# Sliding-window attention in front of two feed-forward stages: from 24 steps of 96 queries to 18 steps of 128

**Profiler page.** How to read it: one execution, slowest core, us unless ns; L and a number is a source line. 1 busy time by engine, 2 the same in 40 slices (tenths; PEclk the granted TensorE clock), 3 DMA queues, 4 the chain that set the end, 5 groups by cost and what they waited for, 6 DMA issues and landing times. The chain is left out here.

```text
span 1007.8 us, 17738 instructions
## 1 busy us (share of the span) xinstructions
PE 992.0 (98%) x6176; PEld 877.2 (87%) x6176; DVE 575.2 (57%) x1189; ACT 445.8 (44%) x1091; POOL 354.9 (35%) x349
## 2 busy tenths in 40 slices
PE   7999999999999999999999999999999999999998
PEld 5878898888889889889888888999898989999896
DVE  4888766576576576576676754434344444424322
ACT  5989665453454544534547333333132323323111
POOL 2656786222222222222231355143241425133241
PEclk9999999999999999999999999999999999999999
DMA  9787356000000000005006154434353533434130
GB/s 203 178 177 170 74 138 227 33 2 1 31 1 31 0 1 31 1 0 186 14 12 231 55 187 137 144 108 143 130 176 113 177 130 109 142 125 154 41 110 30
DMA packets 101252, 99.60 MB, mean 99 GB/s; under 512 B 72707, under 2 KB 73187, under 8 KB 101184
## 3 DMA queue, kind: packets, MB, share of 16 engines
q1 hardware_dynamic: 86352, 66.38, 22.2%
q0 software_dynamic: 10000, 31.15, 10.0%
q10 hardware_dynamic: 4832, 1.18, 0.7%
HBM read 80.61 MB, written 20.07 MB: 100 GB/s over the span
## 5 line engine op out<-in xcount | busy, mean ns | idle before, releaser
L1807 POOL TENSOR_TENSOR g_lo<-gate,g_hi 128x384 fp32r<-128x384 f32 x95 | 98.0, 1031 | 278.3 <-ACT g_hi L1099 278.3
L1159 ACT ACTIVATE uh_hi<-ps 128x306 fp32r<-128x306 f32 (+1 forms) x112 | 47.8, 426 | 274.1 <-PE ps L155 270.3
L154 PE MATMUL ps<-ux_lo,w_hi 128*128 128x306 f32 (+1 forms) x448 | 136.5, 305 | 0.0
L155 PE MATMUL ps<-ux_hi,w_hi 128*128 128x306 f32 (+1 forms) x448 | 136.0, 304 | 0.0
L153 PE MATMUL ps<-ux_hi,w_lo 128*128 128x306 f32 (+1 forms) x448 | 135.8, 303 | 0.1
L153 PE MATMUL ps<-x_hi,w_lo 128*128 128x384 f32 x384 | 133.6, 348 | 0.1
L1543 DVE SCALAR_TENSOR_TENSOR uh_lo<-ps,uh_hi 128x306 fp32r<-128x306 f32 (+1 forms) x112 | 53.3, 476 | 136.3 <-ACT uh_hi L1159 127.8
L155 PE MATMUL ps<-x_hi,w_hi 128*128 128x384 f32 x384 | 129.3, 337 | 0.0
L154 PE MATMUL ps<-x_lo,w_hi 128*128 128x384 f32 x384 | 129.2, 337 | 0.0
L153 PE MATMUL ps<-w_hi,g_lo 128*128 128x512 f32 x288 | 114.0, 396 | 0.5 <-DVE g_lo L1504 0.5
L155 PE MATMUL ps<-w_hi,g_hi 128*128 128x512 f32 x288 | 114.0, 396 | 0.0
(11 more groups left out here) (230 smaller groups left out, 2033.3 us busy)
## 6 DMA issues: line engine op xcount, KB each, us to landing
xT<-in_w SPq DMA_DIRECT2D x32, 1024.0 KB, 9.2
out<-table SPq DMA_DIRECT2D x18, 256.0 KB, 3.9
y_rows<-y_sb SPq DMA_DIRECT2D x6, 768.0 KB, 3.5
y_sb<-in_w_out SPq DMA_DIRECT2D x16, 256.0 KB, 3.4
q_raw<-in_q SPq DMA_DIRECT2D x40, 96.0 KB, 3.2
k_raw<-in_k SPq DMA_DIRECT2D x30, 96.0 KB, 2.8
w_raw<-in_w_in SPq DMA_DIRECT2D x4, 512.0 KB, 5.0
v_near<-in_v SPq DMA_DIRECT2D x8, 256.0 KB, 3.7
```

Source lines behind the costliest of these rows:

```text
L154: nc.tensor.matmul(psum, s_hi, m_lo, start=False, stop=False)
L155: return nc.tensor.matmul(psum, s_hi, m_hi, start=False, stop=stop)
L1159: nc.scalar.activation(u_h[0][:, f, piece_at[piece]], psH[:, f % 2, 0:PIECE[piece]], ACT.Relu).then_inc(u_hhi, 1)
L1807: nc.gpsimd.tensor_tensor(g2[1][:, f % 2, :], gate[:, f % 2, :], g2[0][:, f % 2, :], ALU.subtract).then_inc(glo_done, 1)
```

**Timings so far.**

| what | value |
|---|---|
| time, median of 3 runs | 1010.17 us (1008.53 to 1010.84) |
| span of the profiled execution | 1007.8 us |
| TensorE busy in the span | 992.0 us (98%) |
| VectorE, ScalarE, GpSimd busy | 575.2, 445.8, 354.9 us |
| DMA in the whole span | 101252 packets, 99.60 MB |

**Computes.**

```python
scores = scale * q @ k.T                       # scale = 1 / sqrt(64)
rel = pos[:, None] - pos[None, :]
mask_plain = (rel >= 0) & (rel < 32)                       # heads 0 to 3
mask_dil = (rel >= 0) & (rel < 128) & (rel % 4 == 0)       # heads 4 to 7
attn = exp(where(mask, scores, -1e9) - max)
attn = attn / (sum(attn) + 1e-9)
x = (attn @ v), heads side by side             # 2304 x 512
h = x @ w_in; x = (h * cos(h)) @ w_out         # 512 -> 2048 -> 512
noisy = x @ w_gate + log1p(exp(x @ w_noise)) * noise
top-2 experts of 8 by noisy, softmax of the two
out = sum over the two of weight * relu(x @ w1[e]) @ w2[e]   # 512 -> 1024 -> 512
```

**Modification.** The attention stage alone changes. A step now has 128 query rows: two blocks of 64 queries (neighbouring blocks of the near heads, which may lie in two batches), each with 96 keys (64 own, 32 before). For the far heads the two blocks of rows are heads 4, 5 and heads 6, 7 at the same positions, and two residues of the same pair lie side by side as the two 64-wide lanes. Queries and keys are no longer turned step by step: a pair of heads is loaded for a whole batch (queries in partitions 0 to 63, keys in 64 to 127; far heads in rows of 1 KB) and turned in two parts; the four pairs of batch 0 before the first step, the other twelve inside steps 0 to 3 and 5 to 12. Values are loaded once per block, and the 32 rows that a block shares with the one before are copied within SBUF by a DMA. The two halves of the turned probabilities are copied by VectorE and ScalarE, and the probabilities are turned three steps after their scores instead of four (AHEAD). The output bank psO is now the bank of the first half of the turned probabilities. The scores are held in two banks per step as before, with 384 of 512 columns used. There are more masks, kept once each for all steps that share them. Removed lines that the listing above already shows are mostly left out here, and so is the placement of the buffers.

```diff
-TQ = 96
-TK = TQ + WINDOW
-NT = S // TQ
+QB = 2 * WINDOW
+KEYS = QB + WINDOW
+NBK = P // QB
+TPB = S // QB
+STEPS = B * TPB // NBK
 RES = S // DILATION
+LANES = 2
+FB = S // LANES
+U, CH = 48, RES // 48
 PAIRS = H // 2
+NH = H // 2
 DC = DM // P
-STEPS = B * NT
...
+def blocks_of(s):
+    return [divmod(NBK * s + a, TPB) for a in range(NBK)]
+def last_step(b):
+    return (TPB * (b + 1) - 1) // NBK
+def runs(s):
+    out, p = [], QB * s
+    while p < QB * (s + 1):
+        b, rest = divmod(p, FB)
+        rp, j = divmod(rest, RES)
+        n = min(RES - j, QB * (s + 1) - p)
+        out.append((p - QB * s, b, rp, j, n))
+        p += n
     return out
...
+        FIRST_T = 5
...
+        AHEAD = 3
+        def qk_uses(g):
+            return 64 * SLOT_OF[:g + 1].count(SLOT_OF[g])
+        def before_in_slot(g):
+            return max([n for n in range(g) if SLOT_OF[n] == SLOT_OF[g]], default=None)
+        def pair_at(s):
+            return PAIRS + s if s < PAIRS else s + PAIRS - 1 if PAIRS < s < B * PAIRS - 3 else None
+        def load_raw(eng, g, src, p0):
+            b, n = divmod(g, PAIRS)
+            for h in range(2):
+                if is_near(g):
+                    eng.dma_start(near_raw(g)[p0:p0 + QB, :, h, :], src[b, n // 2 * 2 + h].rearrange("(t c) d -> c t d", c=QB)
+                                  ).then_inc(qk_loaded[SLOT_OF[g]], 16)
+                else:
+                    eng.dma_start(far_raw(g, h)[p0:p0 + U].rearrange("p (n x) -> p n x", n=CH),
+                                  src[b, NH + n // 2 * 2 + h].rearrange("(n u i) d -> u n (i d)", n=CH, i=DILATION)
+                                  ).then_inc(qk_loaded[SLOT_OF[g]], 16)
+        def far_pieces(s):
+            return sum(len(runs(n)) for n in range(s % FAR_RING, s + 1, FAR_RING))
+        def far_copies(s):
+            return len([n for n in range(s % FAR_RING, s + 1, FAR_RING) if n > 0])
+        W_STEPS = (2, 3, 5, 6, 8, 9, 11, 12)
+        X_STEP = STEPS - DC
...
+            def load_near(b):
+                if b >= 2:
+                    sp.wait_ge(pv_done, last_step(b - 2) + 1)
+                sp.dma_start(near_val[b % 2][WINDOW:KEYS].rearrange("p h t d -> p (h t) d"),
+                             v[b, 0:NH].rearrange("h (t c) d -> c (h t) d", c=QB)).then_inc(near_own[b % 2], 16)
+            def near_previous(b):
+                sp.wait_ge(near_own[b % 2], 16 * (b // 2 + 1))
+                sp.dma_start(near_val[b % 2][0:WINDOW, :, 1:TPB, :].rearrange("p h t d -> p h (t d)"),
+                             near_val[b % 2][QB:KEYS, :, 0:TPB - 1, :].rearrange("p h t d -> p h (t d)")
+                             ).then_inc(near_before[b % 2], 16)
+            def load_far(s):
+                if s >= FAR_RING:
+                    sp.wait_ge(pv_done, s - FAR_RING + 1)
+                    sp.wait_ge(far_before[(s + 1) % FAR_RING], 16 * far_copies(s - FAR_RING + 1))
+                for off, b, rp, j, n in runs(s):
+                    rows = v[b, NH:H].rearrange("h (j r) d -> j h (r d)", r=DILATION)
+                    sp.dma_start(far_val[WINDOW + off:WINDOW + off + n, s % FAR_RING].rearrange("p h e d -> p h (e d)"),
+                                 rows[j:j + n, :, rp * LANES * D:(rp + 1) * LANES * D]).then_inc(far_own[s % FAR_RING], 16)
+            def far_previous(s):
+                sp.wait_ge(far_own[(s - 1) % FAR_RING], 16 * far_pieces(s - 1))
+                if s >= FAR_RING:
+                    sp.wait_ge(pv_done, s - FAR_RING + 1)
+                sp.dma_start(far_val[0:WINDOW, s % FAR_RING].rearrange("p h e d -> p (h e d)"),
+                             far_val[QB:KEYS, (s - 1) % FAR_RING].rearrange("p h e d -> p (h e d)")
+                             ).then_inc(far_before[s % FAR_RING], 16)
+            def load_qk(g):
+                if before_in_slot(g) is not None:
+                    sp.wait_ge(kt_done, 2 * before_in_slot(g) + 2)
+                load_raw(sp, g, q, 0)
+                load_raw(sp, g, k, 64)
...
+            load_qk(PAIRS)
+            load_near(0)
+            load_far(0)
+            load_qk(PAIRS + 1)
+            load_far(1)
             load_w(0)
...
+            load_qk(PAIRS + 2)
+            load_far(2)
+            sp.wait_ge(val_zero, 3)
+            LOADS = {0: 7, 2: 8, 3: 9, 5: 11, 6: 10, 7: 13, 8: 12, 9: 15, 10: 14}
+            for s in range(STEPS):
+                if s in LOADS:
+                    load_qk(LOADS[s])
+                if 1 <= s < STEPS - 2:
+                    load_far(s + 2)
+                if s + 1 < STEPS:
+                    far_previous(s + 1)
+                if s == 0:
+                    near_previous(0)
+                if s in (1, 9, 13):
+                    load_near((1, 9, 13).index(s) + 1)
+                if s in (3, 11, 15):
+                    near_previous((3, 11, 15).index(s) + 1)
...
+            def turn_qk(g, sub):
+                before = 2 * g + sub if g >= PAIRS else 2 * (g - 2) + sub + 1 if g >= 2 else 0
+                if before:
+                    pe.wait_ge(q_evac, before)
+                    pe.wait_ge(k_evac, before)
+                if sub == 0:
+                    pe.wait_ge(qk_loaded[SLOT_OF[g]], qk_uses(g))
+                if g == 0:
                     pe.wait_ge(ident_in, 16)
...
+                psq, psk = psQK(g, sub)
+                if is_near(g):
+                    for n, t in enumerate(range(FIRST_T) if sub == 0 else range(FIRST_T, TPB)):
+                        cols = slice(n * QB, (n + 1) * QB)
+                        both = near_raw(g)[:, t].rearrange("p h d -> p (h d)")
+                        x = nc.tensor.transpose(psq[:, cols], both[0:QB], ident[0:QB, 0:QB])
+                        y = nc.tensor.transpose(psk[:, cols], both[QB:P], ident[QB:P, QB:P])
                 else:
...
+                    for n in range(CH):
+                        for rp in range(LANES):
+                            cols = slice((rp * CH + n) * U, (rp * CH + n + 1) * U)
+                            lanes = far_raw(g, sub)[:, (n * LANES + rp) * P:(n * LANES + rp + 1) * P]
+                            x = nc.tensor.transpose(psq[:, cols], lanes[0:U], ident[0:U, 0:U])
+                            y = nc.tensor.transpose(psk[:, cols], lanes[64:64 + U], ident[64:64 + U, 64:64 + U])
                 x.then_inc(qt_done, 1)
...
+                y.then_inc(kt_done, 1)
             def scores(s):
...
+                blocks = blocks_of(s)
+                ready = 2 * PAIRS * (blocks[-1][0] + 1)
+                pe.wait_ge(q_evac, ready)
+                pe.wait_ge(k_evac, ready)
                 if s == 0:
                     pe.wait_ge(cast, 2)
...
+                    pe.wait_ge(zeroed, ZEROED)
                 if s >= 2:
                     pe.wait_ge(exp_done, s - 1)
                 for e in range(2):
...
+                    for kind in range(2):
+                        nc.tensor.matmul(psS(s)[:, e, kind * 2 * KEYS:(kind + 1) * 2 * KEYS], identb[:],
+                                         mask[:, MASK_OF[s][kind], :].unsqueeze(1).to_broadcast([P, 2, KEYS]),
+                                         start=(kind == 0), stop=False, skip_group_check=True)
+                at = s * QB % S
+                for cell in range(PAIRS):
+                    for a, (b, t) in enumerate(blocks):
+                        for e in range(2):
+                            half = slice(e * D, (e + 1) * D)
+                            if cell < 2:
+                                x, y, p = qT_near[b % 2][cell], kT_near[b % 2][cell], t * QB
+                            else:
+                                x, y, p = qT_far[2 * a + cell - 2], kT_far[:, 2 * a + cell - 2, :], at
+                            x = nc.tensor.matmul(psS(s)[a * QB:(a + 1) * QB, e, cell * KEYS:(cell + 1) * KEYS],
+                                                 x[half, p:p + QB], y[half, p:p + KEYS],
+                                                 start=False, stop=(cell == PAIRS - 1), skip_group_check=True)
                 x.then_inc(s_done, 1)
             def transpose_prob(s):
                 pe.wait_ge(norm_done, s + 1)
                 if s >= 1:
...
+                    pe.wait_ge(pt_evac_b, s)
+                if s >= 2:
+                    pe.wait_ge(o_evac, s - 1)
+                for n in range(H):
+                    for a in range(NBK):
+                        rows = slice(a * QB, (a + 1) * QB)
+                        x = nc.tensor.transpose(psT(a)[:, n * QB:(n + 1) * QB], prob[rows, s % 3, n, :], ident[rows, rows])
                 x.then_inc(pt_done, 1)
             def weigh_values(s):
...
+                blocks = blocks_of(s)
+                if s < STEPS - 1:
+                    pe.wait_ge(pt_evac, s + 2)
                 else:
                     pe.wait_ge(o_evac, s)
...
+                pe.wait_ge(pt_evac, s + 1)
+                pe.wait_ge(pt_evac_b, s + 1)
+                for b in sorted({b for b, _ in blocks}):
```

(177 more changed lines are left out.)

273 lines of the change are left out of this document (105 added, 168 removed).

**Outcome.** The kernel now needs 2.2% more time.

The kernel takes 1033.9 us in the median (1030.87 to 1035.34, 4 runs), beside 1010.5 us for the kernel before (1008.53 to 1014.4, 4 runs). The ratio is 1.0217, with a 95% interval of 1.0198 to 1.0237: it is slower by about 2.2%, against a forecast of 1% faster.

What follows compares the result with a forecast made beforehand. ScalarE nearly fills an attention step, and TensorE runs without gaps afterwards. Scores starting at 15.5 us plus 81 us of steps gave 96.5 against 105.8, 9 us less: 1001 us, range 990 to 1013.

Steps and rivals of the forecast that it cites:

- The start: Before the first scores: batch 0's queries and keys (2.36 MB) loaded and turned by about 15.5 us, 6 later.
- The step time: Attention steps: ScalarE needs 4.1 us per step, with TensorE's waits 4.5, so 81 us for 18 steps.
- the shared bank: Values' output shares a bank with turned probabilities; TensorE waits for VectorE's copy, taking the step from 4.1 to 4.5 us.
- late loads into reused places: Attention-stage loads into reused slots: cost back some of the DMA waits spared by fewer packets; no size given.
- Fewer packets: DMA queue in the attention stage, 63136 packets before, mostly 256-byte rows: fewer should spare some DMA waits; no size given.
- What follows the first feed-forward product: After the attention stage: unchanged, TensorE without gaps, so every microsecond that product comes earlier comes off the end.
- The strongest rival: TensorE in attention: product cost doesn't fall with width, 5.8 us a step, stage 120 us, kernel 1024; slower overall 0.16.
- the fewer steps: Attention stage: 18 steps of 4.5 us instead of 24 of 4.0, 81 us against 96.2.

**Why the prediction was wrong.**

The forecast was 1001 us, from a stage that would begin its scores at 15.5 us and take 18 steps of 4.5 us, so that the first feed-forward product would come at 96.5 us instead of 105.8. It came at 124.8 us, 28.3 later than forecast: 6.2 us of that at the start and 22.1 in the steps. The kernel took 1033.9 us, beside 1010.5 before.

**The main cause of the measured outcome is that queries and keys arrive late, at the start and again inside the steps.** TensorE waited 37.0 us for DMAs in the attention stage, against 8.1 us before. A pair is the queries and keys of two heads of a batch, loaded whole. With almost no bytes for four of the five pairs that must land before the first scores, the kernel took 1024.5 us, 9.4 less; with almost none for eight of the later pairs it took 1023.0 us, 10.9 less. The kernel before needed two tiles of 96 queries and keys to begin, and then one small tile per step, loaded ahead into a ring of eight places.

**The start was mis-sized.** The forecast took only the queries and keys of batch 0 (2.36 MB) and set 15.5 us for it. The change has TensorE turn the first half of a fifth pair before the first scores, so that its 0.59 MB must have landed too, and it brings 0.38 MB of masks instead of 0.14 before them: 3.3 MB in all. The scores began at 21.66 us. Up to then the queues moved 181 GB/s, 3.9 MB in all; the 3.3 MB alone are 18 us at that rate, and the 2.36 MB 13 us (estimates). The step of the forecast that failed is the list of bytes, not the rate. With the fifth pair almost without data the scores began at 18.7 us, so it is about 3 of the 6.2 us; how the rest is divided wasn't measured.

**The step time was mis-sized.** The forecast summed the busy time of ScalarE (4.1 us) and added 0.4 us for the shared bank. The steps took 5.7 us on average (103.1 / 18). Waits for DMAs after the first scores make 22 us (4.0, 1.9, 1.4, 8.4, 1.3 and 4.9), about the whole excess of 22.1 us in the steps. The forecast had said that late loads into reused places would cost something back and gave it no number. That was the term that decided. Three steps in which a pair came late took 7.8, 13.3 and 9.9 us, the ten others before the last five 4.3 to 5.7. The last five, which turn no pair and wait for no load, took 4.36 us. That this is close to the 4.5 assumed is luck: ScalarE was busy only 3.6 us in such a step, and what made it were 3.0 us of TensorE's work and 1.37 us of waiting for VectorE. With the output in a bank of its own these steps took 2.9 to 3.5 us.

**Why the loads came late has two parts.** One is bytes: the queues are full up to about 88 us, and a busy queue moved 192 GB/s against 216 before. The other is the issuing. SyncE issues its DMAs one after another at 0.5 to 0.7 us each, and single ones took up to 3.5 us in the first 40 us, where the queues were busy; up to 62 us it issued almost without a pause. It reached the pair that TensorE then waited 8.4 us for about 7 us after its place was free, behind seven other DMAs. With almost no bytes for that pair and most others the wait was still 6.2 us (two kernels). With the loads in the order of their use it was 3.6 us, and the kernel took 1029.9 us (interval of the ratio 1.0169 to 1.0224, which overlaps that of the change). With four DMAs in place of one for each load of far queries or keys the kernel took 1065.4 us, while the queues were less busy (58.4% of 140 us, against 70.8%). Whether it helps to give some of the loads to another engine's queue wasn't tested. The Trainium skill (DMA: Bandwidth & Descriptors, section "Issuing engines are not separate DMA queues") calls the time to initiate a DMA usually small relative to the DMA itself. For one load the trace agrees: 144 KB took 0.46 to 0.67 us of SyncE and in the median 4.1 to 4.7 us from issue to landing. It is the sum of them on one engine that counted here.

**Fewer packets did not help.** The forecast expected that rows of 1 KB would spare DMA waits. Packets fell by a third, and the time per byte rose. The rows of 256 bytes put back moved 213 GB/s while busy. The Trainium skill (DMA: Bandwidth & Descriptors, section "Why small descriptors are slow (HBM only)") gives rows of 256 bytes an overhead per packet; these two runs don't show it as a gain for the longer rows. Which of the new forms of transfer (48 partitions, 64 partitions, rows of 1 KB) is the slower one wasn't measured.

**The shared bank was named and undersized.** One bank for half of the turned probabilities and for the output makes TensorE wait for VectorE, 1.37 us in each late step and 1.0 to 2.0 us at four places of the hand-over to the feed-forward stage. TensorE's waits for VectorE were 14.4 us where they had been 0.3. With a bank of its own for the outputs of the last eight steps the kernel took 1028.25 us, 5.6 less: the last five steps took 16.0 us instead of 21.8.

**What follows the first feed-forward product was taken as unchanged, and it wasn't.** The stretch from there to the routing table's first product took 75.8 us instead of 70.1. Waits for VectorE's copies of the output make 3.3 us of it, products slowed by the clock after a wait about 1.1 (the first feed-forward group took 3.3 us instead of 2.2), and the values' products of one more step, 1.1 us, are now woven into it. But with the output in its own bank the stretch still took 75.0 us, with waits of 1.2 us for GpSimd and 1.0 for VectorE's other work in it. So taking the shared bank away gives back 0.8 us of the 5.7; what holds the rest wasn't isolated.

**The strongest rival was wrong too, though its time, 1024 us, was nearer.** It said that TensorE's products would not become cheaper with their width. They did, from the start of a group to the start of the next: 16 turnings of 64 columns take 0.59 us (37 ns each) where 8 of 96 columns took 0.80 (100 ns), 16 score products 0.83 us where 8 took 1.05, and 16 products by the values 1.08 us where 8 took 0.81. A late step, which turns no queries and keys, has 3.0 us of TensorE's work in it; the same work took 3.2 us before, for three quarters of the queries. What the fewer steps promised is there; an estimate is 17 us (25.8 lost, against 28.9 + 14.1 of new waits), and the waits take more.

**With both causes taken away at once** (all pairs from the fifth on almost without data, output bank apart) the kernel took 1010.55 us in one run, just the time before. What still stood against it were a start of the scores at 18.7 us instead of 9.6, the 6.2 us wait, and 5.8 us more behind the first feed-forward product. That the change would have gained with everything on time is argued from this, not shown.

**What to carry to other kernels.**

Larger units of work, loaded whole before they are used, move the start of the first product back by their bytes, and here nothing later gave that back: list every byte that must land before it, masks and the next unit too. Before fewer and larger steps are counted as a gain, check that the place of each load comes free at least the issuing time of everything ahead of it, plus its transfer and landing, before its use. A step that changes how many DMAs one engine issues is to be priced in that engine's time, DMA by DMA, even where the bytes fall.

**What the runs showed of the hardware that was not expected.**

TensorE's granted clock fell in the stretches where it waited for loads, and the products after a wait ran slower. After, in three stretches (columns: stretch, its length, busy us of PE, PEld, DVE, ACT, POOL, granted clock, DMA share, GB/s):

```profile
22.00:54.00 32.00, 22.02 (x479) 18.09 (x477) 15.65 (x35) 21.48 (x107) 9.92 (x8) 0.84 1.11 201
54.00:68.00 14.00, 5.63 (x114) 4.71 (x110) 4.23 (x11) 5.78 (x29) 3.79 (x3) 0.67 0.93 226
68.00:124.00 56.00, 38.86 (x995) 32.97 (x996) 33.54 (x80) 40.00 (x197) 22.55 (x18) 0.93 0.59 119
```

The stretch around the 8.4 us wait has 0.67 of the full clock, a mix of the 1.2 and 2.4 GHz levels, and from 29.3 to 38.0 us, behind the 4.0 us wait, it is 0.50, the 1.2 GHz level. Before, it was 1.00 in both 10 to 60 and 60 to 105 us. The four mask products of the step at 67.31 us show 0.82 us, those of the step at 54.03 us 0.51. A wait for a load thus costs more than its length. At the very start the column is no guide: it says 1.00 from 9.6 to 13.8 us in the kernel before, and the four mask products there show 1.06 us, against 0.60 later.

Four times as many DMAs with the same bytes left the queues less busy and cost 31 us: the limit was the engine that issues, which no busy row of the page shows. Its times stand only in the timeline of its own queue.
